# Tile 0's loads moved ahead of the row maxima, in a kernel of gated attention and two expert layers

**Profile.** The page is one execution under the profiler, slowest core; times in us unless marked ns, Lnnn a source line. Parts: engine busy times, 40 slices in busy tenths (PEclk is TensorE's granted clock), DMA queues, the critical chain, the costliest instruction groups (busy, mean ns, idle before and its releaser), DMA issues.

```text
span 581.2 us, 8810 instructions
## 1 busy us (share of the span) xinstructions
PE 538.9 (93%) x2735; PEld 364.8 (63%) x2736; DVE 229.0 (39%) x502; ACT 134.7 (23%) x283; POOL 100.0 (17%) x121
## 2 busy tenths in 40 slices
PE   2699994489999999999999999999998999999996
PEld 2688993366656666666656666666675465565654
DVE  6197886931121213121211212131102656556643
ACT  3435453001111111111111111111111223323222
POOL 2425540121011001100110110010006112213000
PEclk9999998589999999999999999999998999999999
DMA  5957853557777721101100111010062111111100
GB/s 169 285 166 236 240 177 117 182 177 249 235 230 219 224 107 50 38 23 38 50 25 25 50 38 35 26 50 11 23 203 81 34 34 45 56 34 47 33 23 23
DMA packets 32707, 59.68 MB, mean 103 GB/s; under 512 B 5536, under 2 KB 21888, under 8 KB 32560
## 3 DMA queue, kind: packets, MB, share of 16 engines
q1 hardware_dynamic: 24288, 42.28, 23.1%
q0 software_dynamic: 3136, 10.03, 6.2%
q10 hardware_dynamic: 5264, 7.12, 3.5%
HBM read 49.96 MB, written 9.45 MB: 102 GB/s over the span
## 4 chain that ended last, share of the span: by engine, by line
PE 86%; DVE 6%; DMA 3%; issue 2%; ACT 1%; SPq 1%; POOL 0%; DVEq 0%; POOLq 0%; ACTq 0%
PE ps_y L1134 23%; PE ps_a L1113 9%; PE ps_lr L1113 9%; PE ps_y L1185 8%; PE ps_a L1177 6%; PE ps_lr L1177 5%; PE ps_b L1123 5%; PE ps_y L1052 3%; PE ps_lr L1103 3%; PE ps_a L1103 2%; PE ps_t L1090 2%; PE ps_b L1194 2%; PE ps_a L1025 2%; PE ps_b L1034 1%; DMA mb_sb<-m_dram 1%
## 5 line engine op out<-in xcount | busy, mean ns | idle before, releaser
L1134 PE MATMUL ps_y<-w_sb,hT 128*128 x496 | 138.7, 433 | 0.5 <-DVE hT L859 0.5
L859 DVE COPY hT<-ps_b 128x512 f32<-128x512 f32 x86 | 55.4, 686 | 209.4 <-PE ps_b L1123 182.4
L1134 PEld LDWEIGHTS ps_y<-w_sb,hT 128*128 128x128 f32 x496 | 93.1, 190 | 42.8 <-issue 8.4
L475 POOL DMA_INDIRECT xg<-x_dram,token_idx x31 | 29.6, 955 | 245.1 <-PE ps_t L1090 240.2
L1113 PE MATMUL ps_a<-w_sb,xT 128*128 x128 | 57.7, 593 | 0.0
L1185 PE MATMUL ps_y<-wout_sb,hT 128*128 128x320 f32 x192 | 53.9, 433 | 1.9 <-DVE hT L859 1.9
L1113 PE MATMUL ps_lr<-w_sb,xT 128*128 x120 | 55.5, 605 | 0.0
L1185 PEld LDWEIGHTS ps_y<-wout_sb,hT 128*128 128x128 f32 x192 | 35.6, 190 | 16.1 <-DVE hT L859 2.4
L576 ACT COPY y_sb<-ps_y 128x320 f32<-128x320 f32 x31 | 13.2, 426 | 122.7 <-PE ps_y L1134 122.7
L1113 PEld LDWEIGHTS ps_lr<-w_sb,xT 128*128 128x128 f32 x120 | 21.6, 189 | 26.5 <-issue 26.5
L1113 PEld LDWEIGHTS ps_a<-w_sb,xT 128*128 128x128 f32 x128 | 23.1, 190 | 23.3 <-issue 23.3
(11 more groups left out here) (164 smaller groups left out, 559.3 us busy)
## 6 DMA issues: line engine op xcount, KB each, us to landing
w_sb<-w SPq DMA_DIRECT2D x8, 1280.0 KB, 6.2
w_sb<-w SPq DMA_DIRECT2D x16, 512.0 KB, 4.3
mb_sb<-m_dram SPq DMA_DIRECT2D x12, 512.0 KB
y_dram<-y_sb ACTq DMA_DIRECT2D x31, 160.0 KB, 1.8
kvo_sb<-kvo SPq DMA_DIRECT2D x12, 324.0 KB
qk_sb<-qk SPq DMA_DIRECT2D x24, 160.0 KB
w_sb<-w SPq DMA_DIRECT2D x16, 128.0 KB, 5.0
gate_o<-og ACTq DMA_DIRECT2D x1, 1920.0 KB, 7.6
```

Of the source, the lines that this page charges most:

```text
L475: pool.indirect_dma_start(out=xg[:, b % 2], out_offset=None, in_=x_dram, in_offset=bass.IndirectOffsetOnAxis(ap=token_idx[:, b:b + 1], axis=0)
L859: dve.tensor_copy(hT[:, n * 4:n * 4 + 4], ps_b[:, n].rearrange("p (k s) -> p k s", s=P)).then_inc(ready, 1)
L1134: last = pe.matmul(ps_y[:, 0:DM], hT[:, k], w.rearrange("p o n -> p (o n)"), start=(k == 0), stop=(k == FT - 1))
```

**Old kernel.**

| what | value |
|---|---|
| time, median of 3 runs | 579.95 us (579.08 to 581.56) |
| the profiled execution's own time | 582.91 us |
| its span in the profile | 581.2 us |
| TensorE busy | 538.9 us (93%) |
| VectorE busy | 229.0 us (39%) |
| ScalarE busy | 134.7 us (23%) |
| GpSimd busy | 100.0 us (17%) |
| share of TensorE in the chain that ended last | 86% |

**Reference program.**

```python
def _attn_ref(q, k, v, i_gate, f_gate, o_gate):
    for t in range(S):
        m_new = np.maximum(f_gate[:, :, t] + m, i_gate[:, :, t])
        f_stab = np.exp(f_gate[:, :, t] + m - m_new)
        i_stab = np.exp(i_gate[:, :, t] - m_new)
        m = m_new
        C = f_stab[:, :, None, None] * C + i_stab[:, :, None, None] * np.einsum('bhd,bhe->bhde', vt, kt)
        n = f_stab[:, :, None] * n + i_stab[:, :, None] * kt
        h_tilde = np.einsum('bhde,bhe->bhd', C, qt)
        nq = np.einsum('bhd,bhd->bh', n, qt)[:, :, None]
        y[:, :, t] = sigmoid(o_gate[:, :, t]) * h_tilde / np.maximum(np.abs(nq), 1.0)

def _moe_ref(x, w_gate, w_noise, noise, w1, w2):
    noisy_logits = x @ w_gate + np.log1p(np.exp(x @ w_noise)) * noise
    # softmax over the top 2 of 8, then for each expert e and its tokens:
    out[mask] += top2_w[mask, k, None] * (np.maximum(x[mask] @ w1[e], 0.0) @ w2[e])

def _moe2_ref(x, w_in, w_out, g_ln):
    h = x @ w_in
    solu = h * softmax(h)
    return ((solu - mean) / sqrt(var + 1e-6) * g_ln) @ w_out
```

**Patch.** On the queue of SyncE, tile 0's `qk_sb` and `kvo_sb` are loaded right after the forget gates, as soon as the first memset of `qk_sb` is done; the store of the row maxima and the broadcast loads of `mb_sb` follow. `mb_sb` gets semaphores of its own (`mb_in`), so `tile_in` counts three loads. GpSimd's loop over tiles is written out, and it waits for `mb_in` only ahead of the mask. The input gates move to ScalarE's queue, and `gate_o` is loaded whole directly behind them, with no wait for the gate rows. VectorE waits for the sigmoids first in the first `finish`. TensorE gets 12 warming products in tile 0 ahead of the value product.

```diff
--- before.py
+++ after.py
@@ -209,7 +209,8 @@
 
 
         zeroed = sem("zeroed")
-        gates_in = sem("gates_in")
+        f_in = sem("f_in")
+        i_in = sem("i_in")
         og_in = sem("og_in")
         sigmoids = sem("sigmoids")
         small_in = sem("small_in")
@@ -224,6 +225,7 @@
         factor_args = sem("factor_args")
         factors_ready = sem("factors_ready")
         tile_in = [sem(f"tile_in{u}") for u in range(U)]
+        mb_in = [sem(f"mb_in{u}") for u in range(U)]
         x_out = [sem(f"x_out{u}") for u in range(U)]
         pool_step = sem("pool_step")
         masked = sem("masked")
@@ -304,8 +306,7 @@
                 sp.sem_inc(s, 16)
             for s in x_out:
                 sp.sem_inc(s, 32)
-            sp.dma_start(f_row[:], gates[0]).then_inc(gates_in, 16)
-            sp.dma_start(i_row[:], gates[1]).then_inc(gates_in, 16)
+            sp.dma_start(f_row[:], gates[0]).then_inc(f_in, 16)
 
             def load(t, u):
                 for odd in range(2):
@@ -318,9 +319,10 @@
             def load_mb(t, u):
                 rows = m_dram[ds(t, 1)].rearrange("o h s -> o (h s)")
                 sp.dma_start(mb_sb[:, u].rearrange("p h s -> p (h s)"),
-                             rows.broadcast_to([P, H * P])).then_inc(tile_in[u], 16)
-
-
+                             rows.broadcast_to([P, H * P])).then_inc(mb_in[u], 16)
+
+            sp.wait_ge(zeroed, 1)
+            load(0, 0)
             sp.wait_ge(gate_rows, 4)
             for b in range(B):
                 sp.dma_start(m_dram.rearrange("(c b) h s -> b h c s", b=B)[b],
@@ -328,8 +330,6 @@
                              ).then_inc(m_out, 16)
             sp.wait_ge(m_out, 32)
             load_mb(0, 0)
-            sp.wait_ge(zeroed, 2)
-            load(0, 0)
             for u in range(1, U):
                 load(u, u)
                 load_mb(u, u)
@@ -422,27 +422,25 @@
             pool.wait_ge(turned_copied, 2)
             pool.wait_ge(factors_ready, 1)
             behind = pool.to_reg(-NEG)
-            with pool.Fori(0, NT // U) as it:
-                for u in range(U):
-                    t = it * U + u
-
-                    pool.wait_ge(tile_in[u], 64 * (it + 1))
-                    pool.wait_ge(update_done, done(t - R))
-                    pool.tensor_tensor(
-                        kw[:, u % 2], kvo_sb[:, u, H * DV:KVO].rearrange("p (h d) -> p h d", h=H),
-                        factors[:, 0, ds(t, 1), :].rearrange("p o h -> p (o h)").unsqueeze(2)
-                        .broadcast_to([P, H, D]), ALU.mult).then_inc(kw_ready, 1)
-
-
-                    pool.affine_select(out=mb_sb[:, u], in_=mb_sb[:, u], pattern=[[0, H], [1, P]],
-                                       compare_op=ALU.is_ge, fill=behind, base=0, channel_multiplier=-1
-                                       ).then_inc(masked, 1)
-
-                    pool.wait_ge(state_ready, done(t - R))
-                    pool.tensor_tensor(
-                        state_f[0:KP, u % 2], state[0:KP, u % 2, 0:H],
-                        factors[0:KP, 2, ds(t, 1), :].rearrange("p o h -> p (o h)").unsqueeze(2)
-                        .broadcast_to([KP, H, DV]), ALU.mult).then_inc(state_faded, 1)
+            for t in range(NT):
+                u = t % U
+                pool.wait_ge(tile_in[u], 48 * (t // U + 1))
+                pool.wait_ge(update_done, done(t - R))
+                pool.tensor_tensor(
+                    kw[:, t % 2], kvo_sb[:, u, H * DV:KVO].rearrange("p (h d) -> p h d", h=H),
+                    factors[:, 0, t].unsqueeze(2).broadcast_to([P, H, D]), ALU.mult).then_inc(kw_ready, 1)
+
+
+                pool.wait_ge(mb_in[u], 16 * (t // U + 1))
+                pool.affine_select(out=mb_sb[:, u], in_=mb_sb[:, u], pattern=[[0, H], [1, P]],
+                                   compare_op=ALU.is_ge, fill=behind, base=0, channel_multiplier=-1
+                                   ).then_inc(masked, 1)
+
+                pool.wait_ge(state_ready, done(t - R))
+                pool.tensor_tensor(
+                    state_f[0:KP, t % 2], state[0:KP, t % 2, 0:H],
+                    factors[0:KP, 2, t].unsqueeze(2).broadcast_to([KP, H, DV]), ALU.mult
+                    ).then_inc(state_faded, 1)
 
             pool.wait_ge(x_ready, done(NT - 1))
             pool.wait_ge(qk_done, done(NT - 1))
@@ -513,7 +511,7 @@
                 act.sem_inc(s, R)
             act.sem_inc(b_relu, R)
 
-            act.wait_ge(gates_in, 32)
+            act.dma_start(i_row[:], gates[1]).then_inc(i_in, 16)
             act.dma_start(gate_o[:], og).then_inc(og_in, 16)
             act.wait_ge(zeroed, 2)
             for k, (k0, kn) in enumerate(KT):
@@ -662,10 +660,11 @@
             dve.memset(state[:], 0.0).then_inc(rows_set, 1)
             dve.memset(ps_b[:, 1], 0.0).then_inc(rows_set, 1)
             dve.memset(ends_row[:, 0, 0:1], NEG).then_inc(rows_set, 1)
-            dve.wait_ge(gates_in, 32)
+            dve.wait_ge(f_in, 16)
             dve.tensor_tensor_scan(b_row[:], keep_row[:], f_row[:], 0.0, ALU.mult, ALU.add
                                    ).then_inc(gate_rows, 1)
             dve.wait_ge(gate_rows, 1)
+            dve.wait_ge(i_in, 16)
             dve.tensor_tensor(a_row[:], i_row[:], b_row[:], ALU.subtract).then_inc(gate_rows, 1)
             bc = b_row[:].rearrange("r (c s) -> r c s", c=NCH)
             mc = m_row[:].rearrange("r (c s) -> r c s", c=NCH)
@@ -698,7 +697,6 @@
             dve.tensor_tensor(factors[:, 2], ends_b[:, 0], ends_b[:, 1], ALU.subtract
                               ).then_inc(factor_args, 1)
             dve.wait_ge(factors_ready, 1)
-            dve.wait_ge(sigmoids, 1)
 
             own = ps_y[:, 0:H * DV].rearrange("p (h d) -> p h d", h=H)
             update = ps_state.rearrange("p (h d) -> p h d", h=H)
@@ -716,6 +714,7 @@
 
                 step(dve.tensor_tensor(tden[:], yi[:, t % 2, :, 0:D], den[:].unsqueeze(2).broadcast_to([P, H, D]),
                                        ALU.mult))
+                dve.wait_ge(sigmoids, 1)
                 dve.wait_ge(x_out[t % U], 32 * (t // U + 1))
                 if t >= U:
                     dve.wait_ge(x_turned, done(t - U))
@@ -1018,7 +1017,7 @@
                 u = t % U
                 v1 = kvo_sb[:, u, 0:H * DV].rearrange("p (h d) -> p h d", h=H)
 
-                pe.wait_ge(tile_in[u], 64 * (t // U + 1))
+                pe.wait_ge(tile_in[u], 48 * (t // U + 1))
                 pe.wait_ge(prob_ready, done(t - 1))
                 for h in range(H):
                     rows = slice(ODD * (h % 2), ODD * (h % 2) + D)
@@ -1046,6 +1045,8 @@
                 if t >= 2:
                     logits(t - 2)
 
+                if t == 0:
+                    keep_warm(12)
                 pe.wait_ge(prob_ready, done(t))
                 pe.wait_ge(y_ready, done(t - 1))
                 for h in range(H):
```

**Outcome.** Run time went down by 1.2%.

| | median | range, runs |
|---|---|---|
| kernel before, all runs beside the changed kernel | 582.78 us | 579.08 to 583.54, 7 |
| changed kernel | 575.02 us | 574.15 to 577.83, 7 |

The ratio is 0.9875, with a 95% interval of 0.9846 to 0.9905: 7.3 us less at 582.78 us, between 5.5 and 9.0 (the medians themselves lie 7.8 us apart). The four later runs of the kernel before were slower (582.8 to 583.5) than the three that were known at first (579.1 to 581.6). The spans of the two traces are 581.2 and 572.4 us.

The account below looks back on a forecast made before the run. TensorE was taken to bound the kernel at 93%, except at the start, where waits for the maxima's store and tile 0's loads do. 3.3 + 1.5 + 0.6 = 5.4 us, less half a microsecond, gave 575.1 us, 8 in 10 between 573.2 and 578.0.

Parts of the forecast that it names:

- tile 0 starts 3.3 us earlier: Start of tile 0: with its loads early, GpSimd starts when maxima and factors are in, near 16.5 instead of 19.76.
- The half microsecond taken off for contention: Start of the kernel: deduction from the 5.4 us sum for the earlier loads contending with the gates and the maxima.
- the value product would run at the faster pace, 1.5 us less: Tile 0 on TensorE: almost unbroken work with warming products brings the value product from 3.61 us to tile 1's 2.05 us.
- tile 4 gains 0.6 us: Tile 4: GpSimd's 0.7 us key weighting moves ahead of the wait for the broadcast maxima, through their own semaphore; 0.6 us.
- nothing changes behind the attention: After the early tiles: TensorE sets the pace from tile 5 and keeps the lead; the sum has no later term.
- The way to slower, a pace that doesn't rise: Tile 0: at the slow pace the value product starts at 26.9 instead of 25.5; time about 581.3 us.

**Why the time came out as predicted, and what in the reasons was wrong.**

The change makes the kernel faster by 7.3 us (5.5 to 9.0), where 4.9 us were forecast (579.95 less 575.1). The predicted 575.1 us and the measured 575.02 us agree closer than that, by luck in the base. The main cause is the early load of tile 0's queries, keys and values, which releases GpSimd's chain and lets TensorE go on without a gap: with those loads alone put back the kernel took 579.15 us against 574.20 us for the changed kernel on the same chip. In the first traces of the two kernels the attention ends 5.4 us earlier. A second cause was not foreseen: 24 instructions more in TensorE's stream shorten a pair of gathers over 400 us later, and a low stretch of the granted clock at the dense layers is gone, 2.1 us in the traces. With the 12 warming products taken out the kernel took 580.27 us (0.9961 of the kernel before on its chip) and had that low stretch; with them put at the head of the stream instead it took 574.32 us (0.9833) and had none. The last 1.3 us between the two traces lie at the routing, and no run ties them to the change.

Point by point:

- That tile 0 starts 3.3 us earlier was right in size (2.9 us at the value product), with the wrong step inside. The prediction had the broadcast maxima land near 16.5, level with the factors, and the value product start near 22.3. It started at 22.66. The factors came at 15.4 already, but the maxima were late and released the mask only at 17.66. Tile 0's loads, most of which moved behind the gates, were still under way when the store of the maxima was issued behind them (their queue moved 0.16 MB from 10 to 11 us, and next to nothing with the loads put back), and the broadcast load was issued at 13.26, where it was 12.59 before and 12.26 with the loads put back. The half microsecond taken off for contention covers it.
- That the value product would run at the faster pace, 1.5 us less, was right: 2.05 us against 3.60. The reason was half right. The pace had risen by 17.5 us, before the new warming products began at 19.05, since the scores followed the old 8 without a gap; the new ones only hold it. Without them the granted clock fell to 0.50 from 24 to 26 us, the value product took 3.10 us and the attention ended 0.8 us later. The Trainium skill, "TensorE: Matmul & The Clock Gate", Part 1, says that the low clock is the default state and activity releases it, and the traces agree: scores in 2.08 us behind an idle stretch of 3.3 us, in 1.36 us behind none.
- That tile 4 gains 0.6 us, by key weighting ahead of the maxima, was near in size (0.9 us, 5.7 instead of 6.6 from the value product before to its own) and wrong as a step: at tile 4 the whole wait of the chain is gone. Its loads are issued at 30.57 instead of 35.59, its key weighting starts at 36.82 instead of 44.37, and TensorE sets the pace from tile 2. What the semaphore of its own does is done at tile 0: in the kernel that counts the maxima with the other loads they hold the scores back, the pace falls, and the attention ends 2.2 us later.
- That nothing changes behind the attention was wrong. The sum was 5.4 us less 0.5, from a base of 579.95 us; the attention gave 5.4 us in one trace and 6.8 in the other, and 3.4 us came behind it, 2.1 at the dense layers and 1.3 at the routing, where no term stood. The centre was met because the kernel before measured 582.78 us when more runs were in: its first three runs, the base of the forecast, lay 2.8 us low, about as much as the missing term. That is luck.
- The way to slower, a pace that doesn't rise, did not come. With tile 0's loads put back it did in part: the granted clock was 0.50 at the scores, and the 12 warming products held the value product until 27.47, when its input had been complete since 24.65.
- Contention, priced at half a microsecond, costs far more where the load is moved by itself. With only the early load, the kernel took 582.80 us against 582.78 before: the output gates landed after 10.1 us instead of 7.6, the store of the maxima beside them took 2.4 us longer, and GpSimd started tile 0 at 19.51 instead of 19.76, now waiting for the broadcast maxima.

What stays open: of the 3.4 us, 1.3 lie at the routing. The low clock lasted 20.5 us there in both traces of the changed kernel and 23.9 us in the other seven, but its length alone does not set the time: with the products at the head the routing took the same 37.7 us as in the changed kernel. What goes with the time is how long after the attention the clock is back, 22.4 us against 25.6 before, and no run tells what sets that. (At 37.7 us a gather of tokens ends the wait, and an earlier clock would gain nothing.) Nor was the early load tried beside early gates with no warming products, so the 5.0 us are its worth within this set and not alone. That the transfer of instructions is what delays the gathers by 0.4 us is read from the rows; the run shows only that the number of instructions ahead decides it, not their place. The Trainium skill, "Runtime: NRT & Kernel Launch", Instruction fetch mechanics, says that sequencers fetch instructions through a DMA queue of their own in blocks, mostly hidden. The rows agree on a queue for instructions (q8), and on mostly hidden, in that these transfers stand nowhere in the chain that ended last; here 0.4 us in a pair of gathers are not hidden.

**What to carry to other kernels.**

Load what doesn't depend on the first computed result ahead of it, but look at what else is in flight: the same early load gave nothing by itself and 5.0 us as part of a set that also kept TensorE going and waited for each input by itself. Filler products are worth placing where the wait behind them is certain to be longer than they are; otherwise they become the wait. A change that adds instructions moves everything that is fetched later, so compare the stages behind the change too before crediting it with the total. And a base of three runs can lie off by as much as a term of the sum (2.8 us here).

**What the runs showed of the hardware that was not expected.**

- 24 instructions more on TensorE's stream, at 3.7 us or at 19 us, shortened a pair of gathers at 430 us from 4.9 or 5.2 us to 4.5 us, and with it TensorE's idle time from 1.21 to 0.85 us; with that the stretch of 3.4 us at a granted clock of 0.50 was gone, whose price was 1.7 us in the first dense product. It was so in all nine traces, three without the 24 instructions and six with them; no run changed the idle time alone.
- The low clock at the routing cost by when it ended and not by how long it lasted: 37.7 us from the first copy of the logits, behind the attention, to the second expert layer both with 20.5 us of it and with 23.9 us, where the clock was back 22.4 and 22.7 us after the copy, and 39.0 us where it was back after 25.6 us.
- The windows view prints a granted clock of 1.00 for the first microseconds of the traces of both kernels, where products took nearly twice as long as later at the same printed clock (16 warming instructions in 3.75 us at 12.6 us, 24 of them in 2.94 us at 19 us of the changed kernel). At the start of a trace durations tell the pace, not that column.
- The same kernel's tile 0 differed by 0.6 us between two traces in when its first broadcast load landed, and its attention end by 1.4 us: a difference of a microsecond in one trace's stage is not yet an effect of a change.
